# Dense stage of an attention and experts kernel: chunks of 512 tokens across batches in place of half batches of 288

## The edit

The 2304 tokens of all batches are walked in chunks of 512, four of them, and a last one of 256; a chunk may span two batches and is then copied and added in two pieces. The hidden tiles and the four output banks are as wide as the chunk, up to a full PSUM bank. The input buffers are single in place of double, of 512 columns. A chunk's inputs are split after the last relu of the chunk before, in two parts of two feature tiles each, and the residual additions follow them on VectorE. The loops over batches are unrolled.

```diff
-    uhi = [sb(f"uhi{i}", [P, DT, HALF], F32R) for i in range(2)]
-    ulo = [sb(f"ulo{i}", [P, DT, HALF], F32R) for i in range(2)]
-    hhi = [sb(f"hhi{i}", [P, HALF], F32R) for i in range(2)]
-    hlo = [sb(f"hlo{i}", [P, HALF], F32R) for i in range(2)]
+    CHUNK = 512
+    chunks = [(lo, min(lo + CHUNK, B * S)) for lo in range(0, B * S, CHUNK)]
+    uhi = sb("uhi", [P, DT, CHUNK], F32R)
+    ulo = sb("ulo", [P, DT, CHUNK], F32R)
+    hhi = [sb(f"hhi{i}", [P, CHUNK], F32R) for i in range(2)]
+    hlo = [sb(f"hlo{i}", [P, CHUNK], F32R) for i in range(2)]
...
+        NC = len(chunks)
+        U_PARTS = [slice(0, DT // 2), slice(DT // 2, DT)]
+        def chunk_width(c):
+            return chunks[c][1] - chunks[c][0]
+        def chunk_pieces(c):
+            lo, hi = chunks[c]
+            return [(b, max(lo, b * S) - b * S, min(hi, (b + 1) * S) - b * S, max(lo, b * S) - lo)
+                    for b in range(B) if max(lo, b * S) < min(hi, (b + 1) * S)]
+        def hidden_bank(c, f):
+            return ptp[(B + f) % 2][:, 0:chunk_width(c)]
...
         TensorE
+            def hidden(c, f):
+                m, n = FT * c + f, chunk_width(c)
...
+                if m >= 2:
+                    pe.wait_ge(h_lo, m - 1)
                 for j in range(DT):
-                    last = product(pe, hidden_bank(f), (w1hi[:, f, j, :], w1lo[:, f, j, :]),
-                                   (uhi[half][:, j, :], ulo[half][:, j, :]), j == 0, j == DT - 1)
+                    if f == 0 and j % (DT // 2) == 0:
+                        pe.wait_ge(u_lo, 2 * c + 1 + j // (DT // 2))
+                    last = product(pe, hidden_bank(c, f), (w1hi[:, f, j, :], w1lo[:, f, j, :]),
+                                   (uhi[:, j, 0:n], ulo[:, j, 0:n]), j == 0, j == DT - 1)
                 last.then_inc(h_done, 1)
+            def share(c, f):
+                n = chunk_width(c)
+                pe.wait_ge(h_lo, FT * c + f + 1)
                 for j in range(DT):
+                    if f == 0 and c:
+                        pe.wait_ge(ch_add, DT * (c - 1) + j + 1)
+                    last = product(pe, banks[j][:, 0:n], (w2hi[:, f, j * P:(j + 1) * P], w2lo[:, f, j * P:(j + 1) * P]),
+                                   (hhi[f % 2][:, 0:n], hlo[f % 2][:, 0:n]), f == 0, f == FT - 1)
                 last.then_inc(g_done, 1)
-            ffn(0)
-            with pe.Fori(1, B) as b_:
-                ffn(b_)
-            share(B, 0)
+            for c in range(NC):
+                for f in range(FT):
+                    hidden(c, f)
+                    if c == 0 and f < DT:
+                        mixed(LAST_MIXED + 2 * f)
+                        mixed(LAST_MIXED + 2 * f + 1)
+                    if f:
+                        share(c, f - 1)
+                share(c, FT - 1)
...
         ScalarE
+            def inputs(c):
+                act.wait_ge(h_add, 2 * DT * (1 if c == 0 else B))
+                if c:
+                    act.wait_ge(h_done, FT * c)
+                for js in U_PARTS:
+                    for b, lo, hi, to in chunk_pieces(c):
+                        last = act.activation(uhi[:, js, to:to + hi - lo],
+                                              xTv[:, b * DT + js.start:b * DT + js.stop, lo:hi], ACT.Copy)
+                    last.then_inc(u_hi, 1)
...
+            for c in range(NC):
+                for f in range(FT):
+                    if c == 0 and f + 2 < FT:
+                        weights(f + 2)
+                    relu(c, f)
+                if c + 1 < NC:
+                    inputs(c + 1)
...
         VectorE
+            def inputs(c):
+                for n, js in enumerate(U_PARTS):
+                    dve.wait_ge(u_hi, 2 * c + n + 1)
+                    for b, lo, hi, to in chunk_pieces(c):
+                        last = dve.tensor_tensor(ulo[:, js, to:to + hi - lo],
+                                                 xTv[:, b * DT + js.start:b * DT + js.stop, lo:hi],
+                                                 uhi[:, js, to:to + hi - lo], ALU.subtract)
+                    last.then_inc(u_lo, 1)
...
+            def residual(c):
+                dve.wait_ge(g_done, FT * (c + 1))
                 for j in range(DT):
-                    x = xTv[:, bass.ds(at(j, DT, b), 1), half * HALF:(half + 1) * HALF]
-                    dve.tensor_tensor(x, chs[j].rearrange("p (a n) -> p a n", a=1), x, ALU.add).then_inc(ch_add, 1)
+                    for b, lo, hi, to in chunk_pieces(c):
+                        x = xTv[:, b * DT + j, lo:hi]
+                        last = dve.tensor_tensor(x, banks[j][:, to:to + hi - lo], x, ALU.add)
+                    last.then_inc(ch_add, 1)
+            for c in range(NC):
+                for f in range(FT):
+                    if c == 0 and f < DT:
+                        add_mixed(LAST_MIXED + 2 * f)
+                        add_mixed(LAST_MIXED + 2 * f + 1)
+                    if c == 0 and f + 2 < FT:
+                        weights(f + 2)
+                    relu(c, f)
+                if c + 1 < NC:
+                    inputs(c + 1)
+                residual(c)
```

More of the change, by code:

```diff
@@ L378, in attention_moe_experts_kernel @@
         LAST_MIXED = 2 * DT * (B - 1)
-        def hidden_bank(f):
-            return ptp[(B + f) % 2][:, 0:HALF]
+        NC = len(chunks)
[8 more added lines that the diff above has]
+            return ptp[(B + f) % 2][:, 0:chunk_width(c)]
         def barrier(e):
@@ L692, in _ @@
             barrier(pool)
-            pool.wait_ge(g_done, 2 * FT * B)
+            pool.wait_ge(g_done, FT * NC)
             pool.memset(x2hi[:, :, S:SP_].bitcast(F32), 0.0)
@@ L939, in _ @@
                             mixed((b - 1) * 2 * DT + n)
[L942 to L950, removed]
+            def hidden(c, f):
+                m, n = FT * c + f, chunk_width(c)
+                if c == 0:
                     pe.wait_ge(wf_hi, f + 1)
@@ L955, in hidden @@
                         pe.wait_ge(t_lo, B - 1)
-                if exists(b, c32 - 2):
-                    pe.wait_ge(h_lo, at(c32 - 1, 32, b))
+                if m >= 2:
+                    pe.wait_ge(h_lo, m - 1)
                 for j in range(DT):
-                    last = product(pe, hidden_bank(f), (w1hi[:, f, j, :], w1lo[:, f, j, :]),
-                                   (uhi[half][:, j, :], ulo[half][:, j, :]), j == 0, j == DT - 1)
+                    if f == 0 and j % (DT // 2) == 0:
+                        pe.wait_ge(u_lo, 2 * c + 1 + j // (DT // 2))
+                    last = product(pe, hidden_bank(c, f), (w1hi[:, f, j, :], w1lo[:, f, j, :]),
+                                   (uhi[:, j, 0:n], ulo[:, j, 0:n]), j == 0, j == DT - 1)
@@ L1194, in _ @@
                 if b == B - 1:
-                    inputs(0, 0)
+                    inputs(0)
                 act.wait_ge(t_ps, b + 1)
@@ L1202, in _, with relu @@
                     weights(b)
[L1205 to L1227, removed]
+            def relu(c, f):
+                m, n = FT * c + f, chunk_width(c)
+                act.wait_ge(h_done, m + 1)
+                if m >= 2:
+                    act.wait_ge(g_done, m - 1)
+                act.activation(hhi[f % 2][:, 0:n], hidden_bank(c, f), ACT.Relu).then_inc(h_hi, 1)
+            for c in range(NC):
[5 more added lines that the diff above has]
+                    inputs(c + 1)
             def x2_split(b, j):
                 act.activation(x2hi[:, j:j + 1, 0:S], xTv[:, bass.ds(at(j, DT, b), 1), :], ACT.Copy).then_inc(x2_hi, 1)
-            act.wait_ge(g_done, 2 * FT * B)
+            act.wait_ge(g_done, FT * NC)
             act.wait_ge(w_in, 16 * WEIGHTS_IN)
@@ L1501, in _ @@
                     weights(b)
[L1504 to L1514, removed]
-                for j in range(DT):
-                    x = xTv[:, bass.ds(at(j, DT, b), 1), half * HALF:(half + 1) * HALF]
-                    dve.tensor_tensor(x, chs[j].rearrange("p (a n) -> p a n", a=1), x, ALU.add).then_inc(ch_add, 1)
@@ L1519, in ffn @@
[L1519 to L1539, removed]
+            def relu(c, f):
+                n = chunk_width(c)
+                dve.wait_ge(h_hi, FT * c + f + 1)
+                dve.scalar_tensor_tensor(out=hlo[f % 2][:, 0:n], in0=hidden_bank(c, f), scalar=0.0,
+                                         in1=hhi[f % 2][:, 0:n], op0=ALU.max, op1=ALU.subtract).then_inc(h_lo, 1)
+            def residual(c):
+                dve.wait_ge(g_done, FT * (c + 1))
+                for j in range(DT):
+                    for b, lo, hi, to in chunk_pieces(c):
+                        x = xTv[:, b * DT + j, lo:hi]
+                        last = dve.tensor_tensor(x, banks[j][:, to:to + hi - lo], x, ALU.add)
+                    last.then_inc(ch_add, 1)
```

## The program it belongs to

```python
def _moe_ref(x, U, V, w_ch1, w_ch2):      # x: 4 x 576 x 512
    xt = x.transpose(0, 2, 1)
    h = xt @ U @ V                         # mixes the tokens, rank 32
    u = x + h.transpose(0, 2, 1)
    ch = np.maximum(u @ w_ch1, 0.0) @ w_ch2    # 512 -> 2048 -> 512
    return (u + ch).astype(np.float32)

def reference(**kwargs):
    ...
    attn_out = _attn_ref(**attn_kwargs)
    B, H, S, D = attn_out.shape
    x = np.ascontiguousarray(attn_out.transpose(0, 2, 1, 3)).reshape(B, S, H * D)
    x = _moe_ref(x=x, **moe_kwargs)
    return _moe2_ref(x=x, **moe2_kwargs)
```

## Baseline

| | before |
|---|---|
| time, median of 3 runs (range) | 1074.55 us (1070.44 to 1077.39) |
| the profiled execution's own time | 1079.29 us |
| its span in the profile | 1077.4 us |
| granted TensorE clock, mean | 0.949 |
| busy: TensorE matmul / weight load | 92% / 84% |
| busy: VectorE / ScalarE / GpSimd | 45% / 41% / 15% |
| TensorE's share of the chain that ended last | 85% |
| dense stage, first to last matmul start | 371.34 to 781.51 us |

### Profiler output for the unedited kernel

The page is one execution under the profiler, slowest core; times in us unless marked ns, Lnnn a source line. Parts: engine busy times, 40 slices in busy tenths (PEclk is TensorE's granted clock), DMA queues, the critical chain, the costliest instruction groups (busy, mean ns, idle before and its releaser), DMA issues.

```text
span 1077.4 us, 20130 instructions
## 1 busy us (share of the span) xinstructions
PE 991.7 (92%) x6812; PEld 904.2 (84%) x6812; DVE 483.0 (45%) x1320; ACT 441.7 (41%) x1148; POOL 161.3 (15%) x151
## 2 busy tenths in 40 slices
PE   4699999999998899999999999999968989889896
PEld 2587877878777699999999999999968878788785
DVE  2466666666665863212112121212165564555542
ACT  1466666666664442111111111111145556465553
POOL 4424242332430000000000000000052002020000
PEclk7799999999999999999999999999987989889888
DMA  4653444445310155000000000000000011110111
GB/s 109 150 126 98 112 100 114 116 109 121 88 45 2 44 173 138 1 1 1 1 2 0 0 0 0 0 0 0 0 23 23 7 39 39 29 32 34 45 40 49
DMA packets 91298, 54.08 MB, mean 50 GB/s; under 512 B 68048, under 2 KB 76240, under 8 KB 91248
## 3 DMA queue, kind: packets, MB, share of 16 engines
q1 hardware_dynamic: 91248, 53.43, 19.2%
HBM read 34.46 MB, written 4.79 MB: 36 GB/s over the span
## 4 chain that ended last, share of the span: by engine, by line
PE 85%; issue 6%; DVE 4%; ACT 2%; POOL 1%; DMA 1%; SPq 0%; DVEq 0%; POOLq 0%; ACTq 0%
PE slot L734 10%; PE slot L736 10%; PE slot L735 10%; PE ptp L778 8%; PE ptp L734 7%; PE ptp L735 6%; PE ptp L736 6%; PE slot L758 5%; PE O L734 4%; PE O L736 4%; PE O L735 4%; PE slot L759 4%; PE slot L860 3%; PE slot L829 2%; DMA KX<-QK 1%
## 5 line engine op out<-in xcount | busy, mean ns | idle before, releaser
L1081 ACT ACTIVATE Pb<-biased,row_min 64x576 f32<-64x576 f32 (+4 forms) x240 | 145.1, 604 | 161.0 <-DVE row_min L1333 159.8
L1507 DVE SCALAR_TENSOR_TENSOR hlo<-ptp,hhi 128x288 fp32r<-128x288 f32 x128 | 58.4, 456 | 283.1 <-ACT hhi L1211 282.9
L1211 ACT ACTIVATE hhi<-ptp 128x288 fp32r<-128x288 f32 x128 | 52.5, 410 | 313.8 <-PE ptp L736 313.6
L734 PE MATMUL slot<-hhi,w2hi 128*128 128x288 f32 x512 | 151.1, 295 | 0.5 <-DVE hlo L1507 0.5
L734 PE MATMUL ptp<-uhi,w1hi 128*128 128x288 f32 x512 | 151.5, 296 | 0.0
L735 PE MATMUL ptp<-ulo,w1hi 128*128 128x288 f32 x512 | 151.3, 295 | 0.0
L736 PE MATMUL slot<-hhi,w2lo 128*128 128x288 f32 x512 | 150.8, 295 | 0.0
L735 PE MATMUL slot<-hlo,w2hi 128*128 128x288 f32 x512 | 150.7, 294 | 0.0
L736 PE MATMUL ptp<-uhi,w1lo 128*128 128x288 f32 x512 | 150.7, 294 | 0.0
L1333 DVE CUSTOM_DVE_ANT_0 biased<-slot,ncum 64x576 f32<-64x576 f32 (+4 forms) x160 | 86.5, 541 | 117.5 <-PE slot L762 100.4
L778 PE MATMUL ptp<-identf,Pb 128*128 128x128 f32 (+1 forms) x720 | 116.9, 272 | 22.6 <-issue 19.9
(11 more groups left out here) (157 smaller groups left out, 1891.3 us busy)
## 6 DMA issues: line engine op xcount, KB each, us to landing
KX<-QK SPq DMA_DIRECT2D x48, 288.0 KB, 3.8
ncum<-neg_cum SPq DMA_DIRECT2D x32, 288.0 KB, 3.7
qkn<-in_q SPq DMA_DIRECT2D x32, 128.0 KB, 2.5
qkn<-in_k SPq DMA_DIRECT2D x32, 128.0 KB, 2.3
vn<-in_v SPq DMA_DIRECT2D x32, 128.0 KB, 2.7
w1raw<-in_moe_w_ch SPq DMA_DIRECT2D x16, 256.0 KB, 2.8
w2raw<-in_moe_w_ch SPq DMA_DIRECT2D x16, 256.0 KB, 3.0
out<-osb SPq DMA_DIRECT2D x16, 256.0 KB, 2.0
```

Source lines behind the costliest of these rows:

```text
L734: pe.matmul(out_ap, a[0], b[0], start=first, stop=False)
L1081: act.activation(Pb[i][0:w, 0:n], biased[0:w, m % 2, 0:n], ACT.Exp, bias=row_min[0:w, m % 10:m % 10 + 1], scale=-1.0, accum_out=row_sum[u] ...
L1211: act.activation(hhi[f % 2][:, :], hidden_bank(f), ACT.Relu).then_inc(h_hi, 1)
L1507: dve.scalar_tensor_tensor(out=hlo[f % 2][:, :], in0=hidden_bank(f), scalar=0.0, in1=hhi[f % 2][:, :], op0=ALU.max, op1=ALU.subtract).then ...
```

## Measured

Faster: a run takes 0.99% less time than it did.

| | before | after |
|---|---|---|
| time, median of 12 runs each | 1076.87 us (1070.44 to 1081.1) | 1067.14 us (1063.15 to 1069.61) |
| ratio of the times | | 0.9901, 95% interval 0.9882 to 0.9920 |
| profiled execution: time / span | 1079.29 / 1077.4 us | 1068.57 / 1066.7 us |
| dense stage, first to last matmul start | 371.34 to 781.51, 410.17 us | 374.51 to 772.53, 398.02 us |

A forecast was written before the change was run, and what follows sets the result against it. TensorE was taken to bound the dense stage, at number of matmuls times start interval. Saving 12.3 us there less 1.5 us for mixing and seams gave 10.8 us, so 1064 us, range 1058 to 1071.

The forecast's parts named there:

- 12.3 us fewer for the matmuls: Dense stage: fewer, wider matmuls at their start intervals take it from 407.0 to 394.7 us.
- 1 us given back in the token mixing: Token mixing: VectorE's longer split of the first inputs, 2048 columns not 1152, delays additions TensorE awaits, about 1 us.
- half a microsecond at the seams: Four chunk seams: refilling the single input buffer is mostly covered by second products, half a microsecond lost in all.
- the two cases: Whole kernel: faster by over 1%, chance 0.50; within 1%, chance 0.44.
- The strongest counter-case: Each seam: VectorE's queue outlasts the cover by 3 to 4 us, four times; about 1078 us, no separate chance.

## Afterwards

### Why the prediction was right, and what it left out

The forecast was 1064 us (1058 to 1071), by 12.3 us fewer for the matmuls, 1 us given back in the token mixing and half a microsecond at the seams. Measured were 1067.14 us and a saving of 9.7 us. Of the 3.1 us above the forecast, 2.3 lie in the starting time, which was taken as 1074.55 us from three runs and is 1076.87 over twelve; the rest lies in the saving, 9.7 us where 10.8 were expected. The ratio, 0.9901, sits on the border between the two cases to which the forecast gave nearly all its chances (faster by over 1%, and within 1%).

**The main cause is the fixed cost of a matmul.** The forecast had read the interval between two starts for 288 and for 512 columns and multiplied by their number; that is the right path, though it named no fixed cost. Each matmul costs about 13 ns beyond its columns, whether it streams 256, 288 or 512 of them (120.0, 132.9 and 226.7 ns from start to start at a granted clock of 1.00). The change has 1920 in place of 3072 for the same columns, which takes the dense stage's matmuls from 408.2 to 394.2 us. The changed kernel with its chunks set back to 288 tokens had a dense stage of 410.13 us from first to last matmul start, against 410.17 us before the change, and was not faster at all (ratio 1.0038, interval 1.0012 to 1.0063): the order, the single buffers and the unrolled loops bring nothing. What the 13 ns consist of is not shown: every one of these matmuls has a weight load of its own, and no run has one without. The load's own time is not what set the 132.9 ns, though loads were in flight for all of 100 us in the middle of the stage before (82.8 us of 100 after): with 256 columns a load and its matmul start every 120.0 ns. On the fixed cost the Trainium skill ("TensorE: Matmul & The Clock Gate", section "Wait — 56ns, not 53.3ns?") gives N divided by 2.4 GHz plus about 2.5 ns; this trace shows 13 ns, with a weight load between any two matmuls, and the measurement decides.

**The term was mis-sized by 1.7 us.** It was put at 12.3 us and is 14.0. The interval of 288 columns had been read as 132.5 ns, by dividing a window of 100 us by 755 instructions; such a count also takes in a matmul that began before the window, since their durations overlap. The period of ScalarE's relu, one for each 24 matmuls, gives 132.9 ns, and over 3072 matmuls 0.4 ns are 1.2 us. The 512 columns were read from the token mixing as 227.5 ns and measured 226.7, another 1.2 us over 1536 matmuls. The 256 columns went the other way: they were scaled down from 288 by their columns alone, to 118 ns, as if the fixed cost shrank with them; they measured 120.0, which takes 0.8 us off the gain.

**The wait in the token mixing was right in size.** One microsecond was expected from the longer split of the first inputs; the wait went from 0.94 to 1.84 us.

**What that wait does to the clock was left out of the sum.** After it TensorE's granted clock fell to 0.50 from 372.3 to 379.1 us, 512 columns took 427 ns, and about 3.1 us went: 1.0 in the mixing (its last stretch took 2.22 us and not 1.26) and 2.1 in the dense stage (398.02 us, against 395.92 us in the kernel whose clock stayed up). The wait is the cause: the three profiles with a wait of 1.84 or 2.21 us there all show the drop, and the three with 0.39, 0.71 and 0.94 us don't. With VectorE's split spread over two places the wait was 0.39 us, the clock stayed at 1.00, and the time was 1058.97 us against 1065.21 us for the change as it stands, on the same chip. The kernel before, given a wait of 2.21 us at that place by splitting both halves' inputs there, fell to 0.50 too. The Trainium skill ("TensorE: Matmul & The Clock Gate", section "Part 1: The HAM clock gate") describes a gate between half and full rate that follows how busy TensorE has lately been; the traces agree, with 0.50 and 1.00.

**The two errors partly met.** Between the two profiled executions: matmuls -14.0 us, waits inside the dense stage -0.2 (0.48 to 0.30), the mixing wait +0.9, the clock +3.1, the part before the last batch's mixing +1.3, the part after the dense stage -1.7. That is -10.6 us, and the spans differ by 10.7 (1077.4 to 1066.7). The last two terms lie outside the stages that the change rewrites and are taken for the spread of executions: from the dense stage's last matmul start to the end, one profile of the changed kernel took 294.2 us and another 291.1. The forecast of -10.8 us was right by its mechanism, but its closeness owes something to a gain and a loss that were both short.

**The strongest counter-case did not come.** It had the refill, the additions and the first relu queue on VectorE at each seam for 3 to 4 us. At the first seam the refill ended 1.27 us before the additions could begin, and all four seams together cost TensorE 0.3 us, near the half microsecond put down for them. The kernel before had lost 0.48 us in that stage too, so the change lost nothing there.

### What to carry to other kernels

Where TensorE streams without a gap, count its matmuls: a fixed cost of each (here with the weight load that comes with it), read as the distance of two starts less the columns' time, is what wider tiles save. Read the interval from a periodic event of another engine, not from instructions in a window. Then look at what the wider tile does at its first use, because a wait of TensorE that grew by 0.9 us cost 3 to 4 us more at the half clock, and moving VectorE's 2.4 us of splitting behind some of the additions that TensorE waits for brought it back.

### What the runs showed of the hardware that was not expected

At the half clock the fixed cost is not seen: 512 columns took 427 ns and 288 columns 240 ns, which is the columns' own time at 1.2 GHz (426.7 and 240.0), while at the full clock 13 ns come on top.

The drop doesn't start at a fixed distance from the wait. In the two executions of the changed kernel, after the same wait of 1.84 us, the clock fell about 1.6 us after the wait's end and lasted 6.8 us in one, and fell as the wait ended and lasted some 10 us in the other. In the six traces the waits of a mixing matmul up to 1.14 us were followed by no drop, and those of 1.84 and 2.21 us all were.

Nor is a wait of one length always followed by a drop. Shortly before the token mixing TensorE waits 1.65 or 1.66 us in all six traces; around that wait the clock fell to 0.50 in five of them, and stayed at 1.00 in the first profile of the changed kernel. What else decides it, these traces do not show.
